# Transposing x for a two-layer MLP by VectorE blocks and a DRAM scratch instead of by TensorE

## The diff under test

Steps 0 to 2 keep TensorE's transposes. From step 3 on VectorE leaves the mixed x in `acc`, turns it in 32x32 blocks (`nc.vector.transpose`), rounds the blocks to a high part and subtracts for the low part, both in `x_parts`. Four DMAs, one for each 32 partitions, write the parts to a DRAM scratch, and three DMAs read it back as xT1 and, twice, xT2, each with two buffers by the step's parity. TensorE waits for these loads ahead of the step's first product. ScalarE's copies of xT and VectorE's lows of xT are gone there. The order of the tokens within a step changes with it, so the output is stored by four DMAs of 32 partitions each. VectorE's program is put in another order: the first tap of a step is taken one step earlier, the sums and the block transpose end between the splits of pairs 1 and 2, and the softmax weights are prepared after the splits of pair 3. Some buffers share memory with `first_taps`, and GpSimd's first addition is triggered by another count.

```diff
--- before.py
+++ after.py
...
@@ -90,21 +95,31 @@
         w_rec = sb("w_rec", [P, STEP * H])
         w_soft = sb("w_soft", [P, STEP, H, K])
         tap = sb("tap", [P, 2, STEP, D])
-        first_taps = sb("first_taps", [P, K, STEP, D])
         wo_sums = sb("wo_sums", [P, GROUP, D])
         scaled_sum = sb("scaled_sum", [P, D])
         acc = sb("acc", [P, STEP, D])
-        attn_a = sb("attn_a", [P, STEP, P])
         attn_b = sb("attn_b", [P, STEP, D2])
-        xT1 = sb("xT1", [P, 2, N], F32R)
-        xT2 = sb("xT2", [P, 2, N], F32R)
-
-
-        r = sb("r", [P, 2, PAIR * N])
+        x_parts = sb("x_parts", [P, 2, BLOCKS, STEP, Q], F32R)
+        xT1s = sb("xT1s", [P, 2, 2, N], F32R)
+        xT2s = sb("xT2s", [P, 2, 2, N], F32R)
+        xT1 = xT1s[:, 0, :, :]
+        xT2 = xT2s[:, 0, :, :]
+        x_bounce = nc.dram_tensor("x_bounce", [2 * D, N], F32, kind="Internal")
+
+
         g_hi = sb("g_hi", [P, 2, GROUP, N], F32R)
         g_lo = sb("g_lo", [P, 2, GROUP, N], F32R)
-        out_sums = sb("out_sums", [P, STEP, 2 * D])
-        out_sb = sb("out_sb", [P, STEP, D])
+        scratch = sb("scratch", [P, 2 * PAIR * N + STEP * (4 * D + P)])
+        first_taps = scratch[:, 0:K * STEP * D].rearrange("p (k t d) -> p k t d", k=K, t=STEP)
+        used = 2 * PAIR * N
+        r = scratch[:, 0:used].rearrange("p (b n) -> p b n", b=2)
+        out_sums = scratch[:, used:used + STEP * 2 * D].rearrange("p (t d) -> p t d", t=STEP)
+        used += STEP * 2 * D
+        out_sb = scratch[:, used:used + STEP * D].rearrange("p (t d) -> p t d", t=STEP)
+        used += STEP * D
+        x_blocks = scratch[:, used:used + STEP * D].rearrange("p (t f i) -> p t f i", t=STEP, i=Q)
+        used += STEP * D
+        attn_a = scratch[:, used:used + STEP * P].rearrange("p (t d) -> p t d", t=STEP)


         hp = ctx.enter_context(nc.psum_tensor("hp", [P, GROUP, N], F32))
...
@@ -238,15 +259,34 @@
                     sp.dma_start(w2_raw[half * D2:(half + 1) * D2, half_cols].rearrange("d (m c) -> d m c", c=P),
                                     by_parity[:, :, half, :]).then_inc(w1_loaded[g], FETCH)

+            def store_by_token(i):
+                sp.wait_ge(out_ready, i + 1)
+                for t in range(STEP):
+                    sp.dma_start(out_rows[:, (i * STEP + t) * row:(i * STEP + t + 1) * row], out_sb[:, t, :]).then_inc(out_stored, FETCH)
+
             def store(i):
                 sp.wait_ge(out_ready, i + 1)
-                sp.dma_start(out_rows[:, bass.ds(i * (STEP * row), STEP * row)], out_sb[:, :, :]).then_inc(out_stored, FETCH)
-
-            def store_last():
-                last_rows = out_rows[:, (STEPS - 1) * STEP * row:STEPS * STEP * row].rearrange("p (t d) -> p t d", t=STEP)
-                for n in range(2):
-                    sp.wait_ge(last_output_ready, n + 1)
-                    sp.dma_start(last_rows[:, n * PAIR:(n + 1) * PAIR, :], out_sb[:, n * PAIR:(n + 1) * PAIR, :]).then_inc(last_stored, FETCH)
+                for t in range(STEP):
+                    sp.dma_start(quarter_rows[:, :, bass.ds(i * (STEP * row) + t * row, row)],
+                                 out_sb[t * Q:(t + 1) * Q, :, :]).then_inc(out_stored, FETCH)
+
+            def bounce(n, parity):
+
+
+                sp.wait_ge(x_parts_ready, n - BY_PE + 1)
+                for q in range(P // Q):
+                    sp.dma_start(x_bounce[:, q * P:(q + 1) * P].rearrange("(b j) c -> j b c", j=Q),
+                                 x_parts[q * Q:(q + 1) * Q, :, :, :, :].rearrange("j a f t i -> j (a f) (t i)").bitcast(F32)
+                                 ).then_inc(x_bounced, FETCH)
+                sp.wait_ge(x_bounced, (P // Q) * FETCH * (n - BY_PE + 1))
+                by_part = x_bounce[:, :].rearrange("(a d) c -> d a c", a=2)
+                sp.dma_start(xT1s[:, parity, :, :].bitcast(F32), by_part[0:P, :, :]).then_inc(xT_loaded[parity], FETCH)
+                for h in range(2):
+                    sp.dma_start(xT2s[h * D2:(h + 1) * D2, parity, :, :].bitcast(F32), by_part[P:D, :, :]).then_inc(xT_loaded[parity], FETCH)
+            def store_last(n, t):
+                sp.wait_ge(last_output_ready, n + 1)
+                sp.dma_start(last_quarter_rows[:, n * PAIR:(n + 1) * PAIR, t * row:(t + 1) * row],
+                             out_sb[t * Q:(t + 1) * Q, n * PAIR:(n + 1) * PAIR, :]).then_inc(last_stored, FETCH)

             def load_wo(g):
                 tiles = slice(g * GROUP, (g + 1) * GROUP)
...
@@ -278,17 +318,36 @@
                 load_x(i + 2, parity)

             loads(0, 0)
-            with sp.Fori(0, (STEPS - 2) // 2 - 1) as j:
-                for n in range(2):
-                    i = 2 * j + 1 + n
-                    loads(i, (1 + n) % 2)
-                    store(i - 1)
-            loads(STEPS - 3, (STEPS - 3) % 2)
-            for i in range(STEPS - 4, STEPS - 1):
-                store(i)
-            store_last()
-            sp.wait_ge(out_stored, FETCH * (STEPS - 1))
-            sp.wait_ge(last_stored, 2 * FETCH)
+            loads(1, 1)
+            store_by_token(0)
+            loads(2, 0)
+            bounce(3, 1)
+            store_by_token(1)
+            loads(3, 1)
+            bounce(4, 0)
+            store_by_token(2)
+            with sp.Fori(0, (STEPS - 8) // 2) as j:
+                loads(2 * j + 4, 0)
+                bounce(2 * j + 5, 1)
+                store(2 * j + 3)
+                loads(2 * j + 5, 1)
+                bounce(2 * j + 6, 0)
+                store(2 * j + 4)
+            loads(STEPS - 4, 0)
+            bounce(STEPS - 3, 1)
+            store(STEPS - 5)
+            loads(STEPS - 3, 1)
+            bounce(STEPS - 2, 0)
+            store(STEPS - 4)
+            bounce(STEPS - 1, 1)
+            store(STEPS - 3)
+            store(STEPS - 2)
+            for t in range(STEP):
+                store_last(0, t)
+            for t in range(STEP // 2):
+                store_last(1, t)
+            sp.wait_ge(out_stored, STEP * FETCH * (STEPS - 1))
+            sp.wait_ge(last_stored, 2 * STEP * FETCH)


         @block.gpsimd
...
@@ -328,23 +387,30 @@
             fold_sums(NG, 2)
             fold_sums(NG + 1, 1)

-            def add_sums(i, first=False):
+            def add_sums(i, first=False, last=False):

                 if first:
                     pool.wait_ge(bias_ready, 1)
                 pool.wait_ge(out_sums_ready, i + 1)
-                pool.wait_ge(g_lo_ready, (i + 1) * PAIRS + PAIRS - 2)
+                if first:
+                    pool.wait_ge(g_lo_ready, 2 * PAIRS - 1)
+                elif last:
+                    pool.wait_ge(g_lo_ready, (i + 1) * PAIRS + PAIRS - 2)
+                else:
+                    pool.wait_ge(tap_ready, K * (i + 3) + 1)
                 nc.gpsimd.tensor_tensor(out_sums[:, :, 0:D], out_sums[:, :, 0:D], out_sums[:, :, D:2 * D],
                                         ALU.add).then_inc(out_added, 1)
                 if not first:
-                    pool.wait_ge(out_stored, FETCH * i)
+                    pool.wait_ge(out_stored, STEP * FETCH * i)
                 pool.wait_ge(out_added, i + 1)
                 nc.gpsimd.tensor_tensor(out_sb[:, :, :], out_sums[:, :, 0:D], bias[:, :].unsqueeze(1).to_broadcast([P, STEP, D]),
                                         ALU.add).then_inc(out_ready, 1)

             add_sums(0, first=True)
-            with pool.Fori(1, STEPS - 1) as i:
+            with pool.Fori(1, STEPS - 3) as i:
                 add_sums(i)
+            for i in range(STEPS - 3, STEPS - 1):
+                add_sums(i, last=True)


         @block.scalar
...
@@ -540,8 +614,10 @@
                         if halo:
                             dve.wait_ge(x_halo_loaded[1], 2 * FETCH)
                             dve.wait_ge(pool_zeroed, PAIR + B)
+                        elif by_pe or after_pe:
+                            dve.wait_ge(sum_ready, sums_before(i))
                         else:
-                            dve.wait_ge(sum_ready, sums_before(i))
+                            dve.wait_ge(x_blocks_ready, i - BY_PE)
                     product = acc[:, :, :] if k == 0 else tap[:, k % 2, :, :]
                     if k > 2:
                         dve.wait_ge(sum_ready, sums_before(i) + k - 2)
...
@@ -551,21 +627,36 @@
                         w_soft[:, :, :, k].unsqueeze(3).to_broadcast([P, STEP, H, G]),
                         ALU.mult).then_inc(tap_ready, 1)
                     if k > 1:
-                        add_tap(i, k - 1)
+                        add_tap(i, k - 1, by_pe)
                 if K - 1 in ks:
-                    add_tap(i, K - 1)
-
-            def add_tap(i, k):
+                    add_tap(i, K - 1, by_pe)
+
+            def add_tap(i, k, by_pe):
                 dve.wait_ge(tap_ready, K * i + k + 1)
                 if k > 1:
                     dve.wait_ge(sum_ready, sums_before(i) + k - 1)
-                if k < K - 1:
```

(165 more changed lines are left out.)

## What the kernel has to compute

```python
w = np.exp(weight_gen - np.max(weight_gen, axis=-1, keepdims=True))
w = w / (np.sum(w, axis=-1, keepdims=True) + 1e-09)        # [4, 4096, 8, 7]
x_unf = x_pad[:, idx, :].reshape(B, S, K, H, group)        # 6 zeros ahead of each batch
x = np.einsum('bshk,bskhg->bshg', w, x_unf).reshape(B * S, 192)
h = x @ w_in                                               # [16384, 2048]
r = np.maximum(h, 0.0)
out = (s * (r * r) + b) @ w_out                            # [16384, 192]
```

## Baseline

| | |
|---|---|
| median time | 1154.13 us |
| the profiled execution's own time, its span | 1154.27 us, 1152.0 us |
| PE (TensorE matmul) busy | 1137.4 us, 99% |
| DVE (VectorE) busy | 900.9 us, 78% |
| ACT (ScalarE) busy | 771.3 us, 67% |
| POOL (GpSimd) busy | 125.8 us, 11% |
| granted TensorE clock | 9 (90% or more of full speed) in all 40 slices |
| chain that ended last | PE 97% |
| transposes on the chain, L724 | 1% |
| DVE g_lo L620, 128x1024 | mean 1224 ns, 256 times |
| DVE rounding copy L613, 128x1024 | mean 691 ns, 125 times |
| DVE tap sum L563, 128x768 | mean 951 ns, 155 times |
| load of x_in, 960 KB | 4.9 us from issue to landing |
| store of out, 384 KB | 2.3 us from issue to landing |

### Its profile

The page is one execution under the profiler, slowest core; times in us unless marked ns, Lnnn a source line. Parts: engine busy times, 40 slices in busy tenths (PEclk is TensorE's granted clock), DMA queues, the critical chain, the costliest instruction groups (busy, mean ns, idle before and its releaser), DMA issues.

```text
span 1152.0 us, 32222 instructions
## 1 busy us (share of the span) xinstructions
PE 1137.4 (99%) x13288; PEld 1056.5 (92%) x13288; DVE 900.9 (78%) x1163; ACT 771.3 (67%) x844; POOL 125.8 (11%) x80
## 2 busy tenths in 40 slices
PE   6999999999999999999999999999999999999998
PEld 5899999999999999999999999999999999999997
DVE  8878877779777788777797777977778877779744
ACT  6776776667666667766676666667666766666674
POOL 2110011110111100111101111011111011110111
PEclk9999999999999999999999999999999999999999
DMA  9301111101111011110011110111101111101000
GB/s 251 60 33 40 52 52 52 31 21 52 52 52 52 14 38 52 52 52 22 29 52 52 52 52 14 38 52 52 52 18 34 52 52 52 50 15 38 14 14 29
DMA packets 20495, 52.98 MB, mean 46 GB/s; under 512 B 2338, under 2 KB 11697, under 8 KB 20477
## 3 DMA queue, kind: packets, MB, share of 16 engines
q1 hardware_dynamic: 18373, 50.57, 13.1%
q0 software_dynamic: 1984, 1.87, 1.0%
q10 hardware_dynamic: 120, 0.28, 0.1%
HBM read 39.83 MB, written 12.58 MB: 45 GB/s over the span
## 4 chain that ended last, share of the span: by engine, by line
PE 97%; DVE 1%; ACT 1%; DMA 0%; SPq 0%; issue 0%; DVEq 0%
PE hp L801 46%; PE op L828 35%; PE op L837 16%; PE hp L724 1%; DMA x_in<-in_x 0%; ACT r L382 0%; PE hp L730 0%; DVE g_lo L620 0%; PE op L740 0%; ACT r L386 0%; PE op L746 0%; SPq L198 0%; DVE out_sb L636 0%; ACT xT L360 0%; DVE out_sums L632 0%
## 5 line engine op out<-in xcount | busy, mean ns | idle before, releaser
L828 PE MATMUL op<-wo,g_hi 64*128 64x384 f32 x4096 | 599.2, 357 | 0.3 <-DVE g_lo L620 0.2
L837 PE MATMUL op<-wo,g_lo 64*128 64x192 f32 x4096 | 528.1, 247 | 0.0
L801 PE MATMUL hp<-xT,w_hi 64*128 64x512 f32 x3072 | 485.4, 390 | 2.3 <-DVE xT L588 0.9
L382 ACT ACTIVATE r<-hp 128x1024 f32<-128x1024 f32 x256 | 257.6, 1019 | 329.2 <-PE hp L801 329.2
L837 PEld LDWEIGHTS op<-wo,g_lo 64*128 64x128 f32 x4096 | 406.2, 188 | 4.4
L828 PEld LDWEIGHTS op<-wo,g_hi 64*128 64x128 f32 x4096 | 399.4, 184 | 5.3 <-DVE g_lo L620 0.7
L620 DVE TENSOR_TENSOR g_lo<-r,g_hi 128x1024 fp32r<-128x1024 f32 x256 | 313.1, 1224 | 33.1 <-ACT g_hi L393 25.6
L801 PEld LDWEIGHTS hp<-xT,w_hi 64*128 64x128 f32 x3072 | 289.8, 184 | 48.3 <-issue 1.3
L801 PE MATMUL hp<-xT,w_lo 64*128 64x512 f32 x1536 | 309.1, 391 | 0.0
L386 ACT ACTIVATE r<-r 128x1024 f32<-128x1024 f32 x256 | 271.0, 1059 | 6.1
L548 DVE TENSOR_TENSOR tap<-x_in,w_soft 128x768 f32<-128x768 f32 x186 | 177.5, 954 | 3.2
(11 more groups left out here) (53 smaller groups left out, 273.7 us busy)
## 6 DMA issues: line engine op xcount, KB each, us to landing
x_in<-in_x SPq DMA_DIRECT2D x30, 960.0 KB, 4.9
out<-out_sb SPq DMA_DIRECT2D x31, 384.0 KB, 2.3
w_in<-in_weight_gen SPq DMA_DIRECT2D x32, 112.0 KB, 2.0
wo_raw<-in_moe_w_out SPq DMA_DIRECT2D x4, 384.0 KB, 7.3
wo_sums<-in_moe_w_out POOLq DMA_DIRECT2D x4, 384.0 KB, 6.9
w_raw<-in_moe_w_in SPq DMA_DIRECT2D x4, 256.0 KB, 5.4
x_in<-in_x SPq DMA_DIRECT2D x1, 768.0 KB, 6.0
w_raw<-in_moe_w_in SPq DMA_DIRECT2D x8, 64.0 KB, 5.1
```

What stands on the lines that cost most here:

```text
L382: nc.scalar.activation(r[:, b, :], hp[:, PAIR * b:PAIR * (b + 1), :], ACT.Relu).then_inc(relu_done, 1)
L801: mm = nc.tensor.matmul(hp[:, j, :], w, xt, start=start, stop=stop)
L828: nc.tensor.matmul(op[:, t, 0:2 * D], g_hi[rows[h], g % 2, j, t * P:(t + 1) * P], wo[rows[h], k, :, :].rearrange("p a d -> p (a d)"), star ...
L837: mm = nc.tensor.matmul(op[:, t, 0:D], g_lo[rows[h], g % 2, j, t * P:(t + 1) * P], wo[rows[h], k, 0, :], start=False, stop=(k == FT - 1 an ...
```

## Timing with the edit

Change in run time: +2.4%.

The changed kernel takes 1181.66 us in the median (1181.36 to 1184.25, 4 runs) against 1154.41 us for the kernel before, measured again beside it: a ratio of 1.0235, 95% interval 1.0211 to 1.0259, slower. The prediction had 1179 us, in a range of 1163 to 1203.

What follows compares the result with a forecast made beforehand. The prediction took TensorE to bound the kernel: 1154.1 us, less 11.6 for transposes, plus 34 for waits on late g_lo, is 1177; allowing for a slower block transpose or late bounce, 1179 us, range 1163 to 1203.

Steps and rivals of the forecast that it cites:

- its transposes were worth 0.40 us a step: On TensorE, 12 transposes in each of 29 steps go, gaining 0.40 us a step, 11.6 us in all.
- the sum: Whole kernel: 1154.1 - 11.6 + 34 is 1177 us; a slower block transpose or late bounce adds to it.
- The added VectorE work: VectorE between g_lo of pair 1 and pairs 2 and 3: some 3.6 to 3.8 us more, with the gaps.
- a slack of 2.5 us: Before the change, g_lo of pair 3 ends at 668.91; TensorE needs it for the second product's third tile at 671.46.
- The block before it: VectorE's block ahead of g_lo of pair 3 can't start earlier, since it follows a ScalarE square; no separate size given.
- The bounce: Parts to next first product, some 15 us: four writes, then three loads, 2.3 to 4.9 us each, should fit.
- 2 us on top: Added to the 1177 us for a slower block transpose or late bounce, giving 1179 us.
- The strongest way to the other side: VectorE's added work fits the 2.5 us slack, bounce in time: 1142.5 us; chance of faster by over 0.5% was 0.13.
- the prediction's estimate of 0.55: VectorE's rounding copy of the parts of x takes 0.55 us, set beside 0.69 us for 1024 elements.

## Review

### Why the prediction was right

The main cause of the slowdown is the place of VectorE's new work: block transpose, copy and subtraction stand ahead of the splits of pairs 2 and 3, so that TensorE waits 1.22 us for the g_lo of pair 3 in each of 28 steps. With that work moved behind those splits and nothing else changed, the kernel took 1150.69 us instead of 1181.66, and the step fell from 36.10 to 34.91 us.

- **TensorE bounds the kernel, and its transposes were worth 0.40 us a step.** Right. With neither wait in the way (no DMAs through the scratch and the parts of x made later) a step took 34.88 us, against 35.28 before the change. Over 29 steps this is the 11.6 us of the sum.
- **The added VectorE work of 3.6 to 3.8 us against a slack of 2.5 us gives a wait of 1.2 us a step.** Right in both terms. The block grew from 5.46 to 9.14 us, 3.68 more; the transpose took 0.98 us (estimated 0.95), the copy 0.56 (0.55), the subtraction 0.96 (0.95). The slack was 2.55 us (668.91 to 671.46), so the rows give a wait of 1.13 us. Measured by the step it is 36.10 - 34.88 = 1.22 us; the 0.09 us more are not in the prediction's terms (the first matmul after the wait alone takes 0.44 us instead of 0.36). Without the subtraction the step fell by 0.99 us, as much as the g_lo of pair 2 moved forward.
- **The block before it can't start earlier, since it follows a ScalarE square.** Right: in the changed kernel VectorE idles 0.78 us for that square ahead of the rounding copy of pair 1, and from there to the g_lo of pair 3 it has no gap above 0.13 us. Before, a tap product filled that idle time, and the copy started as the square ended.
- **The bounce (the writes to the DRAM scratch and the loads from it) fits.** Right in the changed kernel, but for the first one: TensorE waited 2.1 us for it ahead of step 3. From the parts' end (685.94 us) to the next first product (701.81) there are 15.9 us. The kernel with the parts made later shows how much of this is needed: there 11.8 us were just enough, with three waits in the run, 3.0 us in all. The Trainium skill, "DMA: Bandwidth & Descriptors", § Rules for kernel authors, says to issue a DMA early and to wait on its semaphore late, so that its fixed cost overlaps with compute; the traces agree, since removing the whole bounce from the changed kernel gave back only 4.7 of 1181.66 us. Of these, 2.1 us are that first wait, and some 2.5 us a gap ahead of VectorE's rounding copy that was 0.09 us shorter in each step when its wait for the writes was gone. The block transpose alone could not have replaced it: by the Trainium skill, "VectorE: DVE Perf Modes", § The three transpose paths, VectorE turns 32x32 blocks only. The code agrees (each quarter of the partitions is written to its own 128 columns of the scratch); no run here tried another way.
- **The sum.** 1154.4 - 11.6 + 28 x 1.22 = 1177.0 us. The prediction had allowed 2 us on top, for a slower block transpose or a late bounce. The block transpose was not slower; the bounce was late once, by 2.1 us. Of the 4.7 us from the sum to the measured time, 2.1 are this wait, 0.9 come after VectorE's last output instruction (3.2 us to the end instead of 2.3, with eight last stores instead of two), and 1.7 remain. The trace shows three waits for g_lo in the first steps that the kernel before has not, 0.69, 0.16 and 0.83 us. They stand ahead of the first step that runs on a loaded xT and are no part of the prediction. At the first, a g_lo took 2.76 us instead of 1.23 while GpSimd's additions, which the change moves there, ran beside it, and VectorE's work behind it was late too. The last comes while VectorE works without a gap on the taps and sums of step 3, in the new order. No run took these apart.
- **The strongest way to the other side, 1142.5 us, if the work fitted the slack.** It did not fit, but the mechanism was real: with the parts moved and the bounce gone, 1145.42 us.

VectorE's busy share did not show this: 77% of the span, against 78%. What counts is not how full an engine is but how much it has to do between one thing that it waits for (the square of pair 1) and one thing that is waited for (the g_lo of pair 3).

### What to carry to other kernels

When work moves from the engine that bounds the kernel to one with idle time, measure the slack at the place where it is put: from the last thing that the helper waits for to the first of its results that the bounding engine needs. Put work with a far deadline behind work with a near one: here the same instructions, 3 us later, turned +2.35% into -0.3%. Then check the far deadline too, for the results that pass through DRAM had 11.8 us on the way after the move, and landed just in time.

### What the runs showed of the hardware that was not expected

- Tripled DMA work (share of a step 0.12 to 0.36) made no VectorE instruction longer. With the parts of x made later, most steps took 34.88 us with the bounce, the same as without it.
- The 0.09 us a step that went with the DMAs (36.10 to 36.01 us) stood in one gap of VectorE, ahead of the rounding copy, where its wait for the writes was gone too: 0.12 to 0.13 us with this wait in the loop, 0.03 without it, and 0.03 to 0.04 with it outside the loop, where the number waited for is a constant.
- The rounding copy of 768 fp32 elements that reads 32-element runs in another order took 0.56 us, in line with 0.69 us for 1024 contiguous ones; the prediction's estimate of 0.55 had taken this for granted.
- A VectorE instruction that need not wait for the one before starts about 0.08 us before that one's end (copy at 669.98 for 0.56 us, next start at 670.46); one that waits for it starts some 0.03 us after it (copy at 684.39 for 0.56 us, subtraction at 684.98). So taking out a dependent instruction gained 0.99 us, not the 0.88 us between its start and the next.
- In the first steps of the changed kernel VectorE slowed down beside GpSimd: a g_lo took 2.76 us instead of 1.23, and two tap products 3.47 us instead of 1.82, while two GpSimd additions ran from 86.86 to 91.78 us (2.14 and 2.71 us, where such additions take 1.86 and 1.88 in the mean).
